# Weights of the second step brought in w_in first and split outside a tile's chunks; the last tile stored block by block

## The edit

The eight units of steps 0 and 1 now come in the order of the four of w_in and then the four of w_out, each through the stage buffer of its number's parity; steps 2 and 3 keep their order. Of step 1's units, 0 and 1 are split in the last slots of the attention loop, 2 and 3 behind tile 6's chunks, 4 and 5 behind tile 7's chunks, and 6 and 7 behind chunks 1 and 3 of tile 8, the first of step 1. Their loads are issued ahead of the next tile's x. TensorE waits for the last unit of w_in at a step's first chunk and for each unit of w_out at its first use. The last tile's result is stored in three blocks of 256 KB, each as soon as it is drained.

```diff
+    W_ORDER = [(step, i // 2, i % 2) if step > 1 else (step, i % UNITS, i // UNITS)
+               for step in range(STEPS) for i in range(2 * UNITS)]
+    W_AT = {unit: i for i, unit in enumerate(W_ORDER)}
+    SEAM_SLOTS = {END - 3: 0, END - 1: 1}
+    SEAM = {MIXED: ((2, 3), {}, (2, 3)), MIXED + 1: ((4, 5), {}, (4, 5)), MIXED + 2: ((6, 7), {1: 6, 3: 7}, ())}
...
-            def load_half_unit(step, u, n):
+            def load_unit(i):
+                step, u, n = W_ORDER[i]
                 _, w_in, w_out, half, _, _, _ = PLAN[step]
-                wait(sp, w_lo_done, 4 * (UNITS * step + u - 1) + 2 * n + 2)
+                wait(sp, w_lo_done, 2 * (i - 1))
...
-                if g == G + 3:
-                    for half_unit in range(2):
-                        load_half_unit(1, 0, half_unit)
+                if g == G + 4:
+                    for i in range(2):
+                        load_unit(W_AT[1, 0, 0] + i)
             for ti in range(MIXED, len(TILES)):
                 step, _, _ = TILES[ti]
                 partial = PLAN[step][4]
+                for i in SEAM[ti][0] if ti in SEAM else ():
+                    load_unit(W_AT[1, 0, 0] + i)
                 if ti + 1 < len(TILES):
...
                     load_x(ti + 1)
                 t = ti - FIRST[step]
-                if step == 0:
-                    units = (1,) if ti == MIXED else (3,)
-                else:
-                    units = (t,) if t < UNITS and step + 1 < STEPS else ()
-                for u in units:
-                    for half_unit in range(2):
-                        load_half_unit(step + 1, u, half_unit)
                 if ti == MIXED:
                     store_x(ti + 1)
-                    for half_unit in range(2):
-                        load_half_unit(1, 2, half_unit)
+                if step > 0 and t < UNITS and step + 1 < STEPS:
+                    for n in range(2):
+                        load_unit(W_AT[step + 1, t, n])
...
-                sp.wait_ge(mm_drained, first_item(ti + 1))
-                store_y(ti)
-            sp.wait_ge(y_stored, 16 * len(TILES))
+                if ti + 1 < len(TILES):
+                    sp.wait_ge(mm_drained, first_item(ti + 1))
+                    store_y(ti)
+                else:
+                    for m in range(MB):
+                        sp.wait_ge(mm_drained, first_item(ti) + FC + m + 1)
+                        sp.dma_start(tile_ap(out, ti)[:, m, :], y_part(y_out, ti, m)).then_inc(y_stored, 16)
+            sp.wait_ge(y_stored, 16 * (len(TILES) - 1 + MB))
...
+            def unit_ready(unit):
+                pe.wait_ge(w_lo_done, 2 * (W_AT[unit] + 1))
...
                 if first_of_step(ti):
-                    pe.wait_ge(w_lo_done, 4 * UNITS * (step + 1))
+                    unit_ready((step, UNITS - 1, 0))
...
                         if m == 0:
                             pe.wait_ge(g_lo_done, FC * ti + c + 1)
+                            if first_of_step(ti) and c % 2 == 0:
+                                unit_ready((step, c // 2, 1))
...
                 if g in SPLIT_X:
                     high_x(*SPLIT_X[g])
-            for ring in range(2):
-                act.wait_ge(o_stored[ring], 16 * NH)
-            for ring in range(2):
-                act.wait_ge(inv_stored[ring], 8 * PAIRS)
-            act.wait_ge(pt_lo_done, G)
+                if g in SEAM_SLOTS:
+                    if SEAM_SLOTS[g] == 0:
+                        for ring in range(2):
+                            act.wait_ge(o_stored[ring], 16 * NH)
+                        for ring in range(2):
+                            act.wait_ge(inv_stored[ring], 8 * PAIRS)
+                        act.wait_ge(pt_lo_done, G)
+                        act.wait_ge(pv_done, 4 * PAIRS)
+                    high_unit(W_AT[1, 0, 0] + SEAM_SLOTS[g])
...
-                    if ti == MIXED and c in (1, 2):
-                        high_half_unit(1, 0, c - 1)
-                    if ti == MIXED + 1 and c in (4, 5):
-                        high_half_unit(1, 2, c - 4)
+                    if ti in SEAM and c in SEAM[ti][1]:
+                        high_unit(W_AT[1, 0, 0] + SEAM[ti][1][c])
...
                 if ti + 1 < len(TILES):
                     for k in range(KC):
                         high_x(ti + 1, k)
-                for n in range(2):
-                    if step == 0:
-                        high_half_unit(1, 2 * (ti - MIXED) + 1, n)
-                    if step > 0 and t < UNITS and step + 1 < STEPS:
-                        high_half_unit(step + 1, t, n)
+                for i in SEAM[ti][2] if ti in SEAM else ():
+                    high_unit(W_AT[1, 0, 0] + i)
+                if step > 0 and t < UNITS and step + 1 < STEPS:
+                    for n in range(2):
+                        high_unit(W_AT[step + 1, t, n])
```

More of the change, by code:

```diff
@@ L189, in attention_moe_kernel @@
         o_stored = [sem(f"o_stored{i}") for i in range(2)]
-        win_loaded = sem("win_loaded")
-        wout_loaded = sem("wout_loaded")
+        stage_loaded = [sem(f"stage_loaded{i}") for i in range(2)]
         w_hi_done = sem("w_hi_done")
@@ L298, in store_inverse @@
                 sp.dma_start(inv_t[i].rearrange("(s p) -> s p", p=P), inv_row[:, i % 2, :]).then_inc(inv_stored[i % 2], 16)
-            def load_half_unit(step, u, n):
+            def load_unit(i):
+                step, u, n = W_ORDER[i]
                 _, w_in, w_out, half, _, _, _ = PLAN[step]
-                wait(sp, w_lo_done, 4 * (UNITS * step + u - 1) + 2 * n + 2)
+                wait(sp, w_lo_done, 2 * (i - 1))
                 if n == 0:
-                    sp.dma_start(stage[:, 0, :], w_in[u * P:u * P + P, half * FH:half * FH + FH]
-                                 ).then_inc(win_loaded, 16)
+                    sp.dma_start(stage[:, i % 2, :], w_in[u * P:u * P + P, half * FH:half * FH + FH]
+                                 ).then_inc(stage_loaded[i % 2], 16)
                 else:
                     row = half * FH + u * 2 * P
-                    sp.dma_start(stage[:, 1, :].rearrange("p (c n) -> p c n", c=2),
+                    sp.dma_start(stage[:, i % 2, :].rearrange("p (c n) -> p c n", c=2),
                                  w_out[row:row + 2 * P, :].rearrange("(c p) n -> p c n", p=P)
-                                 ).then_inc(wout_loaded, 16)
+                                 ).then_inc(stage_loaded[i % 2], 16)
             def tile_ap(dram, ti):
@@ L387, in _ @@
                 if s in (3, 8) and i < UNITS:
-                    load_half_unit(0, i, s // 8)
+                    load_unit(2 * i + s // 8)
                 if g % BATCH_SLOTS == 2 and g > 2:
@@ L507, in mixed_piece @@
                         pe.wait_ge(x_lo_done, KC * (ti + 1))
-                        pe.wait_ge(w_lo_done, 4 * UNITS)
+                        unit_ready((0, UNITS - 1, 0))
                     wait(pe, mix_drained, mix_item(ti, p))
@@ L517, in mixed_piece @@
                     pe.wait_ge(mask_done, G)
+                if p == FC:
+                    unit_ready((0, UNITS - 1, 1))
                 for c in range(second * FC // 2, (second + 1) * FC // 2):
@@ L731, in copy_o, with high_unit @@
                 act.activation(o_t[:, n % 2, 0:width], pv_out[:, 0:width], ACT.Copy).then_inc(o_copied, 1)
-            def high_half_unit(step, u, n):
-                act.wait_ge((win_loaded, wout_loaded)[n], 16 * (UNITS * step + u + 1))
+            def high_unit(i):
+                step, u, n = W_ORDER[i]
+                act.wait_ge(stage_loaded[i % 2], 16 * (i // 2 + 1))
                 col = n * UNITS * UNIT + u * UNIT
-                act.activation(w_hi[step % 2][:, col:col + UNIT], stage[:, n, :], ACT.Copy).then_inc(w_hi_done, 1)
+                act.activation(w_hi[step % 2][:, col:col + UNIT], stage[:, i % 2, :], ACT.Copy).then_inc(w_hi_done, 1)
             def high_x(ti, k):
@@ L802, in _ @@
                     if s in (0, 5) and 0 < i <= UNITS:
-                        high_half_unit(0, i - 1, s // 5)
+                        high_unit(2 * (i - 1) + s // 5)
                 if g in SPLIT_X:
                     high_x(*SPLIT_X[g])
-            for ring in range(2):
-                act.wait_ge(o_stored[ring], 16 * NH)
-            for ring in range(2):
-                act.wait_ge(inv_stored[ring], 8 * PAIRS)
-            act.wait_ge(pt_lo_done, G)
+                if g in SEAM_SLOTS:
[7 more added lines that the diff above has]
+                    high_unit(W_AT[1, 0, 0] + SEAM_SLOTS[g])
             for ti in range(MIXED, len(TILES)):
@@ L878, in make_x, with low_half_unit, low_unit @@
                 pool.tensor_tensor(place, place, inv_b[:, k, :], ALU.mult).then_inc(x_made, 1)
[L880 to L884, removed]
+            def low_half_unit(i, half):
+                step, u, n = W_ORDER[i]
+                pool.wait_ge(w_hi_done, i + 1)
+                first = half * UNIT // 2
```

(20 more changed lines are left out.)

## The computation

```python
scores = scale * np.matmul(q, k.transpose(0, 1, 3, 2))
thresh = np.max(scores, axis=-1, keepdims=True) - tau
scores = np.where(scores >= thresh, scores, -1000000000.0)
attn = np.exp(scores - np.max(scores, axis=-1, keepdims=True))
attn = attn / (np.sum(attn, axis=-1, keepdims=True) + 1e-09)
x = heads_side_by_side(np.matmul(attn, v))           # [2304, 512]
h = x @ moe_w_in                                     # first layer
x = (h * np.clip(h + 3.0, 0.0, 6.0) / 6.0) @ moe_w_out
h = x @ moe2_w_in                                    # second layer
out = (h * (1.0 / (1.0 + np.exp(-1.702 * h)))) @ moe2_w_out
```

## The kernel as it stood

| what | value |
|---|---|
| median of 3 runs | 1161.23 us (1159.36 to 1161.65) |
| the profiled execution: its own time, its span | 1159.2 us, 1157.4 us |
| TensorE matmul busy | 1093.3 us (94%) |
| VectorE, ScalarE, GpSimd busy | 560.6, 550.1, 490.9 us |
| TensorE in the y phase waited for g_lo (GpSimd), whole span | 4.1 us in 4 waits, the longest 2.9 |
| TensorE in the h phase waited for x_lo (VectorE), whole span | 7.9 us in one wait |
| one unit's w_lo on GpSimd, in the chain of waits at 537.37 us | 2.51 us |
| x_raw of tile 7 made by GpSimd | 515.80 to 522.77 us |
| the last store of out | issued at 1153.45 us; the span ends at 1157.4 us |

### Its profile

One profiled execution on the slowest core, in us unless ns is written; L12 is line 12 of the kernel. 1 busy time (PEld: TensorE's weight loads), 2 busy tenths in 40 slices (PEclk: granted clock), 3 DMA queues, 4 the chain that ended last, 5 costly groups with the idle time before them and its releaser, 6 DMA issues.

```text
span 1157.4 us, 17664 instructions
## 1 busy us (share of the span) xinstructions
PE 1093.3 (94%) x6720; PEld 1027.0 (89%) x6720; DVE 560.6 (48%) x1038; ACT 550.1 (48%) x1034; POOL 490.9 (42%) x582
## 2 busy tenths in 40 slices
PE   4888799999999999878999999999999999999998
PEld 3767599999999989878999999999999999999997
DVE  3889788778877887224322222232222223222221
ACT  4788686867676776235423333333233223332221
POOL 3466655455645563268333332243333222222222
PEclk9999899999999999989999999999999999999999
DMA  3445563256335522454333211222221002222210
GB/s 109 120 129 151 137 143 103 77 134 169 89 93 134 144 74 77 114 139 141 112 119 118 88 60 54 83 91 91 92 91 55 28 28 82 83 82 82 82 55 27
DMA packets 90627, 112.36 MB, mean 97 GB/s; under 512 B 25120, under 2 KB 69296, under 8 KB 90544
## 3 DMA queue, kind: packets, MB, share of 16 engines
q1 hardware_dynamic: 90544, 111.25, 33.3%
HBM read 78.12 MB, written 33.10 MB: 96 GB/s over the span
## 4 chain that ended last, share of the span: by engine, by line
PE 82%; DVE 6%; issue 4%; ACT 4%; POOL 2%; DMA 1%; SPq 0%; ACTq 0%; POOLq 0%; DVEq 0%
PE mm L489 19%; PE score L500 17%; PE tr L489 13%; PE score L498 10%; PE score L451 7%; PE tr L466 6%; PE mm L480 5%; PE mm L498 5%; DVE prob L598 2%; DVE neg_max L590 2%; DVE pt_lo L616 1%; POOL w_lo L884 1%; ACT gate L749 1%; POOL g_lo L894 1%; DMA inv_b<-inv_scratch 1%
## 5 line engine op out<-in xcount | busy, mean ns | idle before, releaser
L894 POOL TENSOR_TENSOR g_lo<-act_f,g_hi 128x384 fp32r<-128x384 f32 (+1 forms) x208 | 197.7, 955 | 421.5 <-ACT g_hi L757 421.5
L489 PE MATMUL mm<-x_hi,w_hi 128*128 128x384 f32 (+1 forms) x512 | 163.7, 320 | 7.9 <-DVE x_lo L622 7.9
L489 PE MATMUL mm<-x_hi,w_lo 128*128 128x384 f32 (+1 forms) x512 | 162.8, 318 | 0.0
L489 PE MATMUL mm<-x_lo,w_hi 128*128 128x384 f32 (+1 forms) x512 | 162.7, 318 | 0.0
L725 ACT ACTIVATE pt_hi<-tr 128x640 fp32r<-128x640 f32 x144 | 101.7, 706 | 96.5 <-PE tr L466 95.7
L752 ACT ACTIVATE gate<-mm 128x384 f32<-128x384 f32 x48 | 23.6, 492 | 220.5 <-PE mm L489 220.5
L451 PE MATMUL score<-k_hi,q_sp 128*128 128x288 f32 x320 | 98.8, 324 | 29.9 <-DVE prob L598 18.6
L616 DVE TENSOR_TENSOR pt_lo<-tr,pt_hi 128x640 fp32r<-128x640 f32 x144 | 118.3, 821 | 16.2 <-ACT pt_hi L725 14.9
L590 DVE TENSOR_REDUCE neg_max<-score 128x1 f32<-128x576 f32 x144 | 108.2, 751 | 31.1 <-PE score L451 28.3
L867 POOL TENSOR_SCALAR thresh<-neg_max,tau_abs 128x1 f32<-128x1 f32 x144 | 42.0, 292 | 186.3 <-DVE neg_max L590 185.4
L466 PE MATMUL tr<-ident,prob 128*128 128x128 f32 x720 | 106.9, 281 | 14.7 <-issue 12.3
(11 more groups left out here) (73 smaller groups left out, 2439.8 us busy)
## 6 DMA issues: line engine op xcount, KB each, us to landing
x_raw<-x_t_scratch SPq DMA_DIRECT2D x18, 768.0 KB, 6.2
q_raw<-in_qT SPq DMA_DIRECT2D x64, 144.0 KB, 2.9
k_raw<-in_kT SPq DMA_DIRECT2D x64, 144.0 KB, 2.8
stage<-in_w_in SPq DMA_DIRECT2D x16, 512.0 KB, 6.8
stage<-in_w_out SPq DMA_DIRECT2D x16, 512.0 KB, 7.1
o_parts_scratch<-o_t SPq DMA_DIRECT2D x32, 160.0 KB, 1.8
x_raw<-o_parts_scratch SPq DMA_DIRECT2D x16, 288.0 KB, 5.3
part<-o_parts_scratch SPq DMA_DIRECT2D x16, 288.0 KB, 6.2
```

The costliest lines, as they stand in the source:

```text
L489: m = pe.matmul(bank[:, 0:width], w[:, col:col + P], x[:, k, 0:width], start=(k == 0 and e == 0), stop=(k == KC - 1 and e == 2))
L894: pool.tensor_tensor(g_lo[:, c, 0:width], act_f[:, c % 2, 0:width], g_hi[:, c, 0:width], ALU.subtract).then_inc(g_lo_done, 1)
```

## On the chip

Faster: a run takes 0.81% less time than it did.

The kernel after takes 1151.85 us (median of 4 runs, 1150.91 to 1153.59) against 1161.44 us (4 runs, 1159.36 to 1163.75) for the kernel before. The ratio is 0.9919, with a 95% interval of 0.9896 to 0.9941: faster by 0.8%. The profiled spans are 1149.8 and 1157.4 us.

What follows compares the result with a forecast made beforehand. TensorE was taken to set the pace, held up by GpSimd at the seam between attention and the wide tiles. 1161.2 - 6 (seam) - 2 (last store) = 1153.2 us, range 1149.5 to 1158.

Steps and rivals of the forecast that it cites:

- The two tiles behind attention lose 8.4 us, of which 6 come back: Tiles 6 and 7 lose 2.4 and 6.0 us against 24.7 us of matmuls each; moving the weight splits returns 6 us.
- The list of waits has 4.1 us of the loss, and much of the rest is the granted clock: In tiles 6 and 7, 4.1 us is waiting on g_lo behind weight splits; clock 0.91 behind the stall explains much more.
- The last store in blocks gives 2 us: At the kernel's end, the last store carries 256 KB instead of 768 KB: about 2.2 us against 4.5, saving some 2.
- Tile 7's x comes about 5 us later, to 515 us, and just in time: Two weight loads ahead of tile 7's x delay it 5 us, to about 515 us, still just in time.
- the path to a slower kernel: Tile 7 could wait for its x, and tile 8's chunks for units 6 and 7: 1164 us; chance of slower 0.04.
- The wait of 7.9 us for tile 6's x stays: Ahead of tile 6, TensorE's 7.9 us wait for that tile's x is left unchanged by the change.
- The last two units of w_out are wanted only late in step two's first tile: w_out's last two units are needed only late in step two's first tile; no separate size given.

## Review

### Why the prediction was right

The forecast was 1153.2 us, 8 us below the kernel before, and the measured median is 1151.85 us, 9.6 us below (ratio 0.9919, interval 0.9896 to 0.9941). **The main cause of the gain is that GpSimd's low parts of the weights no longer stand between a tile's chunks.** At 2.5 us a unit against chunks of 1.6 us they held back g_lo (the low part of the gated result, also made by GpSimd), for which TensorE waits in the y phase. Tile 7, the second of the two tiles behind attention, went from 30.6 to 25.4 us with the change. With only two of the units put back between its chunks, it went back to 30.4 us and the kernel to 1158.1 us; with the old places kept but the four low parts made by VectorE instead of GpSimd, the two tiles got 5.0 us shorter and the kernel took 1154.5 us.

- *The two tiles behind attention lose 8.4 us, of which 6 come back.* Right in mechanism, a little low: tile 6 fell by 1.7 us and tile 7 by 5.3 us, 6.9 in all. Tile 7 came all the way to the pace of undisturbed matmuls, 25.4 us. The 8.4 itself was 1.3 us too high: an undisturbed tile takes 25.4 us and not the 24.7 that I had from 101 matmuls in a window of 13 us, where a matmul cut by the window's edge counts whole. Less this it is 7.1 us, and nearly all of that came back. I had held 2.4 us back for caution without a row for it. The two errors have opposite signs, and that 6 came so close to 6.9 is partly luck.
- *The list of waits has 4.1 us of the loss, and much of the rest is the granted clock.* The waits are right, the clock is real but the smaller part. Behind tile 7's stall the granted clock was 0.50 from 545 to 548 us (1.2 GHz), after TensorE had stood idle for 2.9 us. The 75 matmuls behind the stall took 11.38 us, where the same 75 of tile 6 took 10.15 us at full clock: 1.2 us. My own row gave no more, 0.91 over 11 us. Of the 4.3 us that I had left over, 1.3 were never lost. The other 1.7 or so go where TensorE stops and starts again and the list of waits counts only part of the gap: in tile 6, at full clock, matmuls normally start 0.13 us apart, and one that waited 0.48 us by the list started 0.78 us after the one ahead of it. The Trainium skill says in "TensorE: Matmul & The Clock Gate", Part 1, that the clock is either half or full, and that activity sets which. The trace agrees: single microseconds behind the stall show 0.50 and later ones 1.00, and 0.66 is the mean of a window that has both.
- *The last store in blocks gives 2 us.* Right in kind, the size was somewhat high by the traces: a block lands 2.0 us after its issue (forecast 2.2), but the whole store had landed in 3.5 us and not in its median of 4.5, with the DMA engines idle when it was issued. That is 1.5 us. With the blocks alone the kernel took 0.9983 of its time (0.9974 to 0.9993), 0.8 to 3.0 us.
- *Tile 7's x comes about 5 us later, to 515 us, and just in time.* Right: its last part landed at 516.4 us against 511.3 us before, GpSimd's work on it began there, and TensorE began tile 7 without a wait, 0.5 us after the last x_lo was done. With that x loaded ahead of the weights the time did not change (0.9924, 0.9903 to 0.9944), so the path to a slower kernel cost nothing, with a margin of half a microsecond. Of its other half, the loads of the last two units behind a store, ScalarE felt 0.75 us and TensorE nothing.
- *The wait of 7.9 us for tile 6's x stays.* Right: 8.2 us.
- *The last two units of w_out are wanted only late in step two's first tile.* Right, and it took no wait. When they were put after chunks 4 and 5 of that tile instead of 1 and 3, TensorE waited 2.4 us for g_lo and the tile grew by 4.1 us. The order of the units itself was worth little: in the old order, with all units outside the chunks, TensorE waited 1.4 us before that tile and the kernel took 0.9937 of the time before.

The sum of the terms, 6.9 + 1.3 less 0.6 for a later start of tile 6, is the 7.6 us between the two profiled spans. The other 2 us of the 9.6 between the medians belong to no part of the trace: the profiled execution of the kernel before took 1159.2 us where the median is 1161.4 us. So the forecast's 8 us stand against 7.6 us in the traces.

### What to carry to other kernels

Background work on a helper engine is free only where the helper can catch up before anyone waits for it: two units of 2.5 us after chunks 1 and 3 of a tile cost nothing, and after chunks 4 and 5 of the same tile 4.1 us. Price a short stall of TensorE higher than the list of waits does, for the lower clock behind it and the stops and starts around it: waits of 2.4 and 2.9 us cost 4.1 and 5.0 us. Where an engine waits for the whole of a load, try it in halves: with the making of tile 6's x shared by two engines TensorE's wait for it was 6.9 us, and with its load in halves as well 4.6 us. That kernel took 1147.9 us, 0.9885 of the kernel before.

### What the runs showed of the hardware

- An add or multiplication of two fp32 operands of 128x288 takes VectorE 0.46 us alone and 0.93 to 1.04 us while GpSimd runs its own beside it; GpSimd's add goes from 0.80 to 1.06 us. When both began together (487.98 and 488.03 us), the first of VectorE kept its 0.46 us and GpSimd's was the longer one. The Trainium skill, "GPSIMD Engine Reference", key points, says that GpSimd shares its SBUF interfaces with VectorE and that instructions with two SBUF inputs contend; the trace agrees, and these durations come close to the two engines taking turns.
- A load of 1.7 MB in rows of 1152 bytes kept the DMA engines full (share 1.0) at some 200 GB/s, in the kernel that held back the 1 MB of weights queued behind it. Holding them back gained nothing that could be timed (0.9934 of the kernel before, against 0.9919 with them).
- A 512 KB load of weights landed in 3.5 us when the DMA engines had been idle before it, against a median near 7 us over all such loads of the kernel before. A store of 768 KB took 3.5 us in the same state and 4.5 us in the median. The median of a DMA group is not the price of one that runs by itself.
